# Attention, an expert layer and a mixing layer on one core: block 4's loads, block 5's masks, the Newton steps and the last output in other places

### Which function is being tuned?

```python
def _attn_ref(q, k, v, n_global, n_local):      # 2 x 8 heads x 768 x 64, n_global 8, n_local 96
    scores = scale * np.matmul(q, k.transpose(0, 1, 3, 2)) + bias        # bias = -slope * distance
    scores = np.where(is_global | is_local, scores, -1e9)
    a = np.exp(scores - np.max(scores, axis=-1, keepdims=True))
    return np.matmul(a / (np.sum(a, axis=-1, keepdims=True) + 1e-09), v)
def _moe_ref(x, g_ln, w_ch1, w_ch2):            # x 2 x 768 x 512
    xn = (x - mu) / np.sqrt(var + 1e-06) * g_ln
    return x + np.maximum(xn @ w_ch1, 0.0) @ w_ch2                       # 512 x 2048, 2048 x 512
def _moe2_ref(x, w_theta, w_tok_r, w_tok_i, w_ch):
    theta = x @ w_theta
    y = einsum('ts,bsd->btd', w_tok_r, x * cos(theta)) + einsum('ts,bsd->btd', w_tok_i, x * sin(theta))
    u = x + y
    return u + np.maximum(u @ w_ch, 0.0)
```

### What was edited?

Block 4's q and k are loaded ahead of the first strip of expert weights, and these weights come in two halves with a semaphore each. Block 5's masks move ahead of the first `xnT_low` operations (first part) and directly behind them (second part), with its first exponentials at step 0. The addition of epsilon to the variance (`norm_shift`) comes behind the centring (`norm_scale`) for the first two tiles, and the Newton steps run four steps later everywhere. The last strip of the last output block is computed, added and stored in two halves of 192 tokens; the second half uses a bank of its own.

```diff
@@ -194,6 +194,7 @@
         attnT_ready, attnT_copied = sem("attnT_ready"), sem("attnT_copied")
         attn_ready, x_written, den_step = sem("attn_ready"), sem("x_written"), sem("den_step")
         raw_loaded = [sem(f"raw_loaded{s}") for s in range(2)]
+        first_loaded = [sem(f"first_loaded{s}") for s in range(2)]
         raw_high, w_split = sem("raw_high"), sem("w_split")
         iota_rel = sp_buf[:, 1, 0, 0, :]
@@ -271,7 +272,7 @@
         SECOND_MASKS_AT = {s + 1: k for s, k in MASKS_AT.items()}
         EXPS_AT = {s + 3 * n: k + n for s, k in SCORES_AT.items() for n in range(2)}
         SECOND_EXPS_AT = {s + 2: k for s, k in EXPS_AT.items()}
-        SECOND_MASKS_AT[1], EXPS_AT[1], SECOND_EXPS_AT[2] = 5, 5, 5
+        EXPS_AT[0], SECOND_EXPS_AT[2] = 5, 5
         STATS_AT = {s: k // PAIRS for s, k in BACK_AT.items() if k % PAIRS}
         turn = {}
         for d in range(DC):
@@ -295,12 +296,21 @@
                 src = w2[quarter * FQ:(quarter + 1) * FQ, :].rearrange("(c p) n -> p c n", p=P)
             eng.dma_start(raw[:, j % 2, :, :], src).then_inc(raw_loaded[j % 2], 16)
+        def load_first(eng, half):
+
+            cs = slice(half * DC // 2, (half + 1) * DC // 2)
+            eng.dma_start(raw[:, 0, cs, :], w1[:, 0:FQ].rearrange("(c p) n -> p c n", p=P)[:, cs, :]).then_inc(
+                first_loaded[half], 16)
+
         def split_raw(eng, j, cs=range(DC)):
             hi, lo = (w1h, w1l) if j % 2 == 0 else (w2h, w2l)
             slot = (j // 2) % 2
-            eng.wait_ge(raw_loaded[j % 2], 16 * (j // 2 + 1))
+            if j > 0:
+                eng.wait_ge(raw_loaded[j % 2], 16 * (j // 2 + j % 2))
             for c in cs:
+                if j == 0:
+                    eng.wait_ge(first_loaded[c // 2], 16)
                 eng.tensor_scalar(hi[slot][:, c, :], raw[:, j % 2, c, :], 1.0, 0.0, ALU.mult,
                                   ALU.add).then_inc(raw_high, 1)
                 eng.wait_ge(raw_high, j * DC + c + 1)
@@ -359,8 +369,9 @@
             load_v(1)
             load_qk(3)
             load_v(2)
-            load_raw(sp, 0)
             load_qk(4)
+            for half in range(2):
+                load_first(sp, half)
             sp.dma_start(g_col[:, :], g_ln).then_inc(gain_loaded, 16)
             load_qk(5)
             load_v(3)
@@ -961,6 +972,10 @@
                 last = nc.vector.bn_aggr(mean_var[:, t0 + i, :],
                                          stats[:, t0 + i, 0:parts, :].rearrange("p a b -> p (a b)"))
             last.then_inc(norm.mean_ready, 1)
+
+        def norm_shift(dve, c):
+
+            t0 = c * AT
             dve.wait_ge(norm.mean_ready, c + 1)
             nc.vector.tensor_scalar(rtmp[:, 0, t0:t0 + AT], mean_var[:, t0:t0 + AT, 1], LN_EPS, None,
                                     ALU.add).then_inc(norm.var_ready, 1)
@@ -1215,10 +1230,12 @@
             first_stats(dve, 1)
             norm_variance(dve, 0)
             norm_scale(dve, 0)
+            norm_shift(dve, 0)
+            masks(dve, 5, (0,))
             dve.wait_ge(gain_loaded, 16)
             for d in range(DC):
                 xnT_low(dve, 0, d)
-            masks(dve, 5, (0,))
+            masks(dve, 5, (1,))
             for s in range(EARLY * EARLY_STEPS + 1):
                 c, r = divmod(s, EARLY_STEPS)
                 if s in SECOND_MASKS_AT:
@@ -1238,10 +1255,11 @@
                     dve.wait_ge(x_written, PAIRS * (STATS_AT[s] + 1))
                     norm_stats(dve, STATS_AT[s])
                     norm_variance(dve, STATS_AT[s])
-                if s == 3:
+                    norm_shift(dve, STATS_AT[s])
+                if s == 7:
                     norm_newton(dve, 0)
-                if s - 2 in STATS_AT:
-                    norm_newton(dve, STATS_AT[s - 2])
+                if s - 6 in STATS_AT:
+                    norm_newton(dve, STATS_AT[s - 6])
                 for u in range(AT):
                     if s - 3 - u in STATS_AT:
                         norm_scale(dve, STATS_AT[s - 3 - u], (u,))
@@ -1439,6 +1457,13 @@
         def x_block(b, q, i):
             return x_tiles[:, b, i // AT, q, i % AT, :]
+        def output_pieces(n):
+
+            if n < len(BLOCKS_OUT) - 1:
+                return [(e, slice(0, CN)) for e in range(DC)]
+            return [(e, slice(0, CN)) for e in range(DC - 1)] + [
+                (DC - 1, slice(h * CN // 2, (h + 1) * CN // 2)) for h in range(2)]
+
         def mixing_sync(sp):
             sp.wait_ge(theta_split, 1)
             sp.wait_ge(plain_stored, 16 * TILES)
@@ -1458,10 +1483,10 @@
             def store(n):
                 b, th = BLOCKS_OUT[n]
-                for e in range(DC):
-                    sp.wait_ge(out_ready, n * DC + e + 1)
-                    sp.dma_start(outT[b, e * P:(e + 1) * P, th * CN:(th + 1) * CN],
-                                 u_end[n % 2][:, e, :]).then_inc(out_stored[n % 2], 16)
+                for m, (e, ns) in enumerate(output_pieces(n)):
+                    sp.wait_ge(out_ready, n * DC + m + 1)
+                    sp.dma_start(outT[b, e * P:(e + 1) * P, th * CN + ns.start:th * CN + ns.stop],
+                                 u_end[n % 2][:, e, ns]).then_inc(out_stored[n % 2], 16)
             for j in (P2, P1, P3, P5, P6, P7):
                 load_parts(j)
@@ -1470,7 +1495,7 @@
             for n in range(1, len(BLOCKS_OUT)):
                 store(n)
             for s in range(2):
-                sp.wait_ge(out_stored[s], 16 * len(BLOCKS_OUT) * DC // 2)
+                sp.wait_ge(out_stored[s], 16 * sum(len(output_pieces(n)) for n in range(s, len(BLOCKS_OUT), 2)))
         def mixing_pool(pool):
             def rotate(t):
@@ -1730,10 +1755,10 @@
                     nc.vector.tensor_tensor(to(s), src(s), hi(s).bitcast(F32), ALU.subtract).then_inc(done, 1)
             def outputs(n):
-                for e in range(DC):
-                    dve.wait_ge(v_mm, n * DC + e + 1)
-                    u = u_end[n % 2][:, e, :]
-                    nc.vector.scalar_tensor_tensor(u, channel_bank(n)[e][:, 0:CN], 0.0, u, ALU.max,
+                for m, (e, ns) in enumerate(output_pieces(n)):
+                    dve.wait_ge(v_mm, n * DC + m + 1)
+                    u = u_end[n % 2][:, e, ns]
+                    nc.vector.scalar_tensor_tensor(u, channel_bank(n, m)[:, ns], 0.0, u, ALU.max,
                                                    ALU.add).then_inc(out_ready, 1)
             def apart_sum(s):
@@ -1785,9 +1810,9 @@
             outputs(2)
             outputs(3)
-        def channel_bank(n):
-
-            return mix_bank[0 if n == 3 else 1]
+        def channel_bank(n, m):
+
+            return mix_bank[1][0] if m == DC else mix_bank[0 if n == 3 else 1][m]
         def mixing_tensor(pe):
             operand = {
@@ -1843,15 +1868,17 @@
                 if n == 0:
                     pe.wait_ge(ch_split, 1)
                 pe.wait_ge(u_split, (n + 1) * DC)
-                for e in range(DC):
+                for piece, (e, ns) in enumerate(output_pieces(n)):
                     es = slice(e * P, (e + 1) * P)
+                    if piece == DC:
+                        pe.wait_ge(out_ready, (n - 1) * DC + 1)
                     if n == 0:
                         pe.wait_ge(u_added, P5 * DC + e + 1)
                     elif n < 3:
                         pe.wait_ge(out_ready, (n - 1) * DC + e + 1)
                     for d in range(DC):
                         for m, (wt, ut) in enumerate(((wch, uTh), (wch, uTl), (wcl, uTh))):
-                            last = nc.tensor.matmul(channel_bank(n)[e][:, 0:CN], wt[:, d, es], ut[n % 2][:, d, :],
+                            last = nc.tensor.matmul(channel_bank(n, piece)[:, ns], wt[:, d, es], ut[n % 2][:, d, ns],
                                                     start=(d == 0 and m == 0), stop=(d == DC - 1 and m == 2))
                     last.then_inc(v_mm, 1)
```

### What does the profiler show before the change?

The page is one execution under the profiler, slowest core; times in us unless marked ns, Lnnn a source line. Parts: engine busy times, 40 slices in busy tenths (PEclk is TensorE's granted clock), DMA queues, the critical chain, the costliest instruction groups (busy, mean ns, idle before and its releaser), DMA issues.

```text
span 520.4 us, 8774 instructions
## 1 busy us (share of the span) xinstructions
PE 511.6 (98%) x3326; PEld 466.5 (90%) x3326; DVE 282.9 (54%) x700; ACT 181.6 (35%) x455; POOL 260.7 (50%) x254
## 2 busy tenths in 40 slices
PE   8999999999999999999999999999999998999997
PEld 6788899889988998999889998888888998999997
DVE  7875757558557553322221322155555899995242
ACT  6654454354443521111101220265576323331010
POOL 5892733214404000799999889531345559920000
PEclk9999999999999999999999999999999999999999
DMA  8953044221320003047736625530022566637232
GB/s 242 306 205 89 1 159 159 63 79 41 93 69 0 23 0 122 8 155 274 272 123 240 249 96 213 212 122 1 1 60 64 147 185 164 194 99 216 64 117 91
DMA packets 27691, 65.27 MB, mean 125 GB/s; under 512 B 2816, under 2 KB 12032, under 8 KB 26112
## 3 DMA queue, kind: packets, MB, share of 16 engines
q1 hardware_dynamic: 27504, 64.70, 37.9%
q10 hardware_dynamic: 144, 0.00, 0.0%
HBM read 45.03 MB, written 19.66 MB: 124 GB/s over the span
## 4 chain that ended last, share of the span: by engine, by line
PE 86%; DVE 7%; ACT 3%; issue 2%; POOL 1%; DMA 0%; DVEq 0%; ACTq 0%
PE bank L1091 13%; PE bank L1071 13%; PE bank L1301 13%; PE bank L1319 12%; PE bank L1819 11%; PE bank L1854 6%; PE bank L1591 5%; PE bank L619 4%; PE bank L599 3%; PE bank L572 2%; PE bank L582 1%; DVE apart L1744 1%; DVE apart L1747 1%; PE bank L1001 1%; PE bank L538 1%
## 5 line engine op out<-in xcount | busy, mean ns | idle before, releaser
L1071 PE MATMUL bank<-xnT,w1h 128*128 128x256 f32 x384 | 73.3, 290 | 0.3 <-issue 0.3
L1301 PE MATMUL bank<-xnT,w1h 128*128 128x384 f32 x256 | 65.2, 335 | 0.0
L1071 PEld LDWEIGHTS bank<-xnT,w1h 128*128 128x128 f32 x384 | 59.7, 190 | 2.9 <-issue 1.2
L1071 PE MATMUL bank<-xnT,w1l 128*128 128x256 f32 x192 | 54.2, 282 | 0.0
L1819 PE MATMUL bank<-ring,z_hi 128*128 128x384 f32 x192 | 49.5, 338 | 0.1
L1282 ACT ACTIVATE hTh<-bank 128x384 fp32r<-128x384 f32 x32 | 15.5, 491 | 95.7 <-PE bank L1301 95.7
L522 ACT ACTIVATE sp_buf<-sp_buf,row_max 128x256 f32<-128x256 f32 (+1 forms) x96 | 46.0, 482 | 8.1 <-DVE row_max L463 8.1
L1301 PEld LDWEIGHTS bank<-xnT,w1h 128*128 128x128 f32 x256 | 46.4, 188 | 0.6
L1259 DVE SCALAR_TENSOR_TENSOR hTl<-bank,hTh 128x384 fp32r<-128x384 f32 x32 | 17.7, 557 | 50.7 <-ACT hTh L1282 50.7
L1301 PE MATMUL bank<-xnT,w1l 128*128 128x384 f32 x128 | 42.9, 335 | 0.0
L993 POOL TENSOR_TENSOR rstd<-rtmp,minus_half 128x2 f32<-128x2 f32 x6 | 4.4, 727 | 76.4 <-DVE rtmp L965 76.4
(11 more groups left out here) (173 smaller groups left out, 1285.1 us busy)
## 6 DMA issues: line engine op xcount, KB each, us to landing
ring<-tok_parts SPq DMA_DIRECT2D x42, 384.0 KB, 3.5
tok_parts<-tok_mixed SPq DMA_DIRECT2D x6, 1536.0 KB, 5.7
raw<-w SPq DMA_DIRECT2D x8, 1024.0 KB, 6.5
tok_parts<-tok_plain SPq DMA_DIRECT2D x6, 1152.0 KB, 5.2
tok_sb<-wtokT SPq DMA_DIRECT2D x6, 768.0 KB, 6.8
v_sb<-vwin SPq DMA_DIRECT2D x16, 256.0 KB, 2.9
k_sb<-kcols SPq DMA_DIRECT2D x16, 200.0 KB, 4.2
q_sb<-qT SPq DMA_DIRECT2D x24, 128.0 KB, 4.1
```

The costliest lines, as they stand in the source:

```text
L1071: last = nc.tensor.matmul(bank_of(n)[:, 0:AN], wt[q][:, d, f * P:(f + 1) * P], xnT[:, AT * c:AT * c + AT, low, d, :], start=(d, m) == orde ...
L1301: last = nc.tensor.matmul(h_bank[f % 2][:, 0:CN], wt[slot][:, d, fs], tokens(low, d), start=first, stop=(d == DC - 1 and wt is w1l))
```

### How fast was the old version?

| | before |
|---|---|
| time, median of 3 runs (lowest to highest) | 522.16 us (522.07 to 523.34) |
| the profiled execution: its time; its span | 522.16 us; 520.4 us |
| granted TensorE clock, whole span | 1.00 |
| TensorE busy | 511.6 us (98%) |
| VectorE busy | 282.9 us (54%) |
| ScalarE busy | 181.6 us (35%) |
| GpSimd busy | 260.7 us (50%) |
| transfers | 65.27 MB, mean 125 GB/s |
| chain that ended last, by engine | PE 86%, DVE 7%, ACT 3%, issue 2%, POOL 1%, DMA 0% |

### Did it help?

The edit hardly moved the run time (-0.17%).

The changed kernel took 521.55 us (median of 18 runs, 521.15 to 522.30) beside 522.31 us of the kernel before on the same chip (18 runs, 521.67 to 523.49). The medians are 0.76 us apart; the ratio is 0.9983 with a 95% interval of 0.9976 to 0.9989, which makes it 0.9 us faster, 0.5 to 1.3 us. Of the 18 times of before 8 lie above 522.6 us, of after none.

The account below looks back on a forecast made before the run. TensorE was taken to bound the kernel; -0.66 us early, +0.2 us for the Newton step and +0.25 us at the end sum to -0.2 us, so 521.9 us was predicted, range 520.9 to 522.9 us.

Parts of the forecast that it names:

- Both waits would go: Near the expert layer's start, TensorE's waits of 0.47 us for block 5's exponentials and 0.19 us for VectorE's copy vanish.
- The Newton step at step 7: Newton operations ahead of the fourth hidden group's low parts may make TensorE wait 0.4 us; 0.2 us was counted.
- The loads of block 4 change nothing: Block 4's scores follow TensorE's own work before the change and still would, so its loads bring nothing.
- The end 0.25 us later: Last strip in halves grows from 2.08 to 2.64 us, less 0.21 us on VectorE and about 0.1 us of store.

### Why the time fell by more than forecast, and by less than the early lead

The main cause of the measured 0.9 us (522.31 to 521.55 us, ratio 0.9983) is that TensorE no longer waits around block 5: in the profiled executions the scores of blocks 6 and 7 start 1.10 us earlier (31.07 us for 32.17 us), and the spans differ by 0.9 us. With the masks and exponentials moved alone the same stretch was 0.83 us shorter, and the kernel took 521.97 us (ratio 0.9990, 0.9974 to 1.0005); with the Newton steps moved alone it was 0.42 us shorter. This second part is not stable in before itself: with only the last output strip cut in halves, which leaves the early code as it was, one execution had the same stretch 0.41 us shorter, because its Newton operations fell well among GpSimd's strips. And masks and Newton steps together, without the rest, took 522.37 us beside 522.17 us of before: the lead reaches the end only where no other wait eats it. So the traces show where the 0.9 us come from, while no run with a part of the change has a gain clear of the noise.

A second thing in the times is not explained: 8 of the 18 times of before lie above 522.6 us and none of after. With the loads changed alone 3 of 12 did (8 of 23 of before beside them), and with the last strip in halves alone none of 11 (15 of 35 beside them). This points at the halves rather than at the loads; no profile of before was taken at an upper time, and how the halves would do it stays open.

**The forecast.** No difference that counts, 521.9 us in a range of 520.9 to 522.9 us, by -0.66 us early, +0.2 us for the later Newton step, and +0.25 us at the end, which is -0.2 us in sum. The time lies in the range and under the 0.3% bound, and it fell as forecast, but by four times the sum: two terms were off, both to the same side (0.44 us early, 0.21 us at the end), and one step was wrong.

**Both waits would go, worth 0.66 us: right, and too small.** Both went, and brought 1.10 us. I had added the idle times that the profile prints, 0.47 and 0.19 us. They are counted from the modelled end of the last matmul, and not from the time at which the next could have started: one transpose is recorded as 0.27 us long, while the next starts 0.11 us behind it. By starts: four transposes at 0.11 us from 27.44 us end their turn at 27.88 us, the next began at 28.51 us, a loss of 0.63 us and not 0.47 us; 24 products at 0.061 us from 29.81 us would have been followed at 31.27 us, the next began at 31.58 us, 0.31 us and not 0.19 us. That is 0.94 us; the rest is lost behind the waits, as the eight products from 31.58 us took 0.59 us to the next start, where eight take 0.49 us. Between the starts of the transposes, the products and the scores, before has 0.69 and 0.41 us more than after, 1.10 us together.

**The Newton step at step 7 would give back about 0.2 us: the size was right, for this execution.** The stretch after the scores is 12.15 us for 11.97 us of before, 0.18 us lost. With the masks and the Newton steps moved, and nothing else, it was 12.61 us, with the Newton steps alone 12.64 us, and with the whole change but the old loads 12.00 us. The term ran from 0.03 to 0.67 us, and it goes with where the three operations fall among GpSimd's strips: in the kernel with the Newton steps alone one on 128x2 elements began at 38.39 us, 0.08 us behind a strip of 1.28 us, and ended with it at 39.60 us. The Trainium skill, page "SBUF — State Buffer", section "SBUF: two separate sides", says that VectorE and GpSimd share one pair of ports as an exclusive lock, held for the whole instruction, by a VectorE operation with two inputs in SBUF too; the trace agrees, with that 1.21 us and with 0.13 to 0.16 us for the same kind of operation where it did not wait for a strip. The other later Newton steps cancel: 0.26 us gained near 58 us, 0.29 us lost near 90 us, where transposes wait for a bank that VectorE frees late. The move of the Newton steps therefore shows no gain of its own here: alone it made the kernel slower (523.28 us, ratio 1.0022, 1.0008 to 1.0036), and beside the moved masks it shortened the early stretch by 0.26 us (12.84 to 12.58 us) and lost 0.03 to 0.64 us behind it.

**"The loads of block 4 change nothing": the step that failed.** I read it from one trace, in which the scores of block 4 followed TensorE's own work at 15.09 us. In the old order that holds in some executions only: of six profiles with it, three have TensorE waiting for block 4's k, 0.25, 0.79 and 0.82 us, and of the two with the new order none. Block 3's products, which come behind these scores, started 0.35, 0.88 and 0.96 us later than in before. In the old order k landed between 14.4 and 16.0 us, in the new one at 12.3 and 12.6 us. That the loads change a wait is shown; what it is worth in the time is not. With the order of the loads and the undivided first weights put back, the change took 522.20 us (ratio 0.9997, 0.9985 to 1.0010) for 521.55 us (0.9983, 0.9976 to 0.9989). The intervals overlap a little, so the 0.7 us are likely and not proven; with the loads changed alone the gain was within the noise (0.9995, 0.9985 to 1.0005). Order and halved weights were always changed together, so which of them brings k in time is not known either.

**The end 0.25 us later: right in direction, with one term too small.** The strip took 2.65 us for 2.08 us, 0.57 us more, as estimated (0.56 us), since 192 columns run at 0.110 us per matmul. The Trainium skill, page "TensorE: Matmul & The Clock Gate", section "LDWEIGHTS (loading the stationary operand)", gives columns / 1.2 ns for a weight load, by which 128 columns are an estimated 107 ns; the trace agrees, with 0.110 us from one load to the next, though it records each load as 0.19 us long. VectorE gave 0.20 us back, and the half store and what follows 0.33 us, where I had counted 0.1 us. The sum is 0.04 us later, and with the halves alone the end of the kernel was 0.13 us longer: in the profiled executions they bring nothing. The kernel with them alone took 521.97 us (ratio 0.9993, 0.9984 to 1.0001).

The sum in the traces: 1.10 - 0.18 + 0.26 - 0.29 = 0.89 us of lead at 98 us (0.94 us at 500 us), less 0.04 us at the end: 0.90 us, 520.4 to 519.5 us.

Open: whether the addition of epsilon behind the centring helps. It may move GpSimd's strips against the Newton steps, and was not tried by itself. In the whole change with the old loads, which has it, the loss at step 7 was 0.03 us, and with masks and Newton steps alone, which lacks it, 0.64 us, one execution each; that can be its doing or chance. Nor is it known how often each wait comes, with one profile for each kernel.

### What carries over to other kernels?

Size a wait in a pipelined stream of matmuls by the starts, last start plus the pace of its group against the next start, and allow for a slower first group behind it: the idle times printed were 0.66 us in sum, the starts give 0.94 us, and 1.10 us were lost. A transfer that lands just in time in one trace is a risk and not a zero: look at its landing in a second execution (14.4 us in one and 16.0 us in another, for a start at 15.1 us). A spread of the times (8 of 18 above 522.6 us here) need not come from it. Small VectorE operations with two SBUF inputs may do better where GpSimd is idle, or behind the work that TensorE waits for; the first was not tried. Before halving the last piece, compare the pace of the halves: here 192 columns took 0.110 us for each matmul and 384 took 0.174 us, so that two halves cost 0.57 us more than the whole.

### What did the runs show of the hardware?

The same three Newton operations on 128x2 elements took from 0.8 us (28.71 to 29.52 us) to 1.9 us (28.73 to 30.60 us) in two executions of the same early code, as GpSimd's strips lay against them by less than 0.1 us (a strip began at 28.68 and at 28.61 us); that this phase follows from when GpSimd got its first weights (14.06 and 13.78 us) is likely and was not tested. The issue of one transfer on SyncE took 0.33 to 0.43 us in most cases and up to 2.22 us near 9 us, while the first megabyte of weights was under way, but it does not set the landing of block 4's k. The 2.22 us issue stood behind that of k (8.17 to 8.60 us), which still landed last of all, at 16.0 us; with a k issue of 1.57 us (8.04 to 9.61 us) k landed at 14.4 us. From the start of its issue to its landing k took 6.0 to 7.8 us behind the first weights and 4.5 to 4.8 us ahead of them.
